# Edits of slots, of a queue's order and of one copy's engine in a fused kernel of attention and two pairs of layers

## The chip, the core and the metric

The kernel runs on one core of one Trainium2 chip. The time is the device time of that core in microseconds (us); the kernel before was timed in three runs, and the median stands for it. A profile of one further execution tells what each engine did. The engines are TensorE (PE in the rows, its weight loads PEld), VectorE (DVE), ScalarE (ACT), GpSimd (POOL) and SyncE (SP), which here only issues transfers. Each engine works through its own queue in order and waits at semaphores.

## The reference

Float32 inputs, float32 output, three stages one behind the other:

```python
# q, k, v: (4, 8, 576, 64); attention in a causal window of 64
scores = scale * np.matmul(q, k.transpose(0, 1, 3, 2))
scores = np.where((rel >= 0) & (rel < 64), scores, -1000000000.0)
attn = exp(scores - max); attn = attn / (sum + 1e-09)
x = (attn @ v) as (2304, 512)
# first pair of layers: w1, w2 (512, 1024), w3 (1024, 1024), w_out (1024, 512)
a = x @ w1; b = x @ w2
h = a * b @ w3
x = h @ w_out
# second pair: w_in (512, 2048), w_out (2048, 512)
h = x @ w_in
g = np.maximum(0.01 * h, h)
out = g @ w_out
```

## The kernel before

**Arithmetic.** Each matrix product is done in the fp32r type with numbers split in two: a high part (the number rounded by a copy) and a low part (the number less its high part). One product is three matmuls (L405, L406, L407: high by high, high by low, low by high). A split is one copy, on ScalarE, and one subtraction, on VectorE. `w3 @ w_out` is multiplied out first (16 slots, `wprod_slot`), so that the first pair of layers ends in one product with that matrix. The large products use seven block products P1 to P7 in place of eight (a Strassen-Winograd scheme), for which sums of blocks of the weights and of x are made on VectorE and GpSimd.

**Stages.** (1) The 16 slots of `w3 @ w_out`, from 6 us on, with the first 12 of 36 attention steps between them. (2) 12 rounds, r = 0 to 11, of 14 slots each: a round makes a and b for one pair of column blocks, and VectorE multiplies them to the blocks p11, p12, p21, p22 and their sums (`make_p11` and so on), which SyncE stores to memory (`store_p`, `store_p_late`). A chunk of x of 768 tokens serves four rounds. The other 24 attention steps lie between the slots of rounds 0 to 8. (3) y = p by the multiplied weights, (4) the product with w_in and the leaky maximum, (5) the product with w_out. Stages 3 to 5 run from about 290 us to the end.

**What sets the order.** Tables of slot numbers, by hand. A slot is one block product, six matmuls; `slot_of(r, m)` is slot m of round r (m = -1 is the first one of a round, for r > 0). From round 1 on a round's slots are P5, P2, P2, P1, P1, P5, P6, P6, P3, P7, P7, P3, P4, P4, each name twice, for the a and for the b half. In each engine's loop over the slots the tables say what is put into its queue at that slot:

- `AB_SUMS` (GpSimd): sums of a unit of weights, four operations (`fill_sums`, L777 to L782). Between them GpSimd has the softmax's multiplication by the reciprocal of the sums, one per attention step g (`normalize`, L770). TensorE turns its result (`turn`, L1685) in slot SCORES[g] + 8; GpSimd has it in slot SCORES[g] + 4. Steps 12, 13, 14 have SCORES 5, 8, 11.
- `AB_HI` (ScalarE, L830) and `AB_LO` (VectorE, L1193): a unit's high and low part, in two pieces of 768 and 1024 columns.
- `XS_HI_NEXT` (ScalarE, L867) and `XS_LO_NEXT` (VectorE, L1259, and the sums t1 to t4, of which t3 is L1274): the splits and sums of the next x chunk, in rounds 4 and 8.
- SyncE has a queue of its own. At a round's slot 3 it stores the p blocks of the round before, in three transfers (L588, L591, L597; before each it waits for VectorE), and in the slot behind a step's scores and values it loads q, k (L573) and v (L578) of the steps two further on.

**Waits that matter here.** P6 takes the PSUM bank that VectorE's c11 (`make_c11`, L1328) reads, so TensorE waits for c11 there. P2 of the next round takes the bank that `make_p21` (L1390) reads. c11 and p21 stand in VectorE's queue behind whatever the tables put ahead of them. `make_p11` (L1354), `p_sum1` (L1374) and `make_p21` wait until the store of the same staging block of the round before has landed. SyncE stands still while it waits: for a store to land (L543, L547 are loads into the place from which L553 stored), for VectorE or for TensorE.

**The start.** TensorE's first slot (`first_slot`) needs the high parts of piece 0 (of w3) and piece 1 (of w_out). ScalarE makes both (L818), one behind the other; VectorE makes the low parts (L1181).

## Time and profile before

| | |
|---|---|
| three runs | 733.32, 733.97 (median), 737.0 us |
| profiled execution, its own time | 732.78 us |
| its span, first to last instruction | 730.9 us |
| TensorE busy | 721.8 us (99%), 5032 matmuls |
| its weight loads | 697.3 us (95%) |
| VectorE busy | 530.2 us (73%) |
| ScalarE busy | 417.5 us (57%) |
| GpSimd busy | 101.2 us (14%), none behind the attention and the presums |
| granted TensorE clock | 1.00 throughout |
| memory traffic | 181.13 MB, 248 GB/s over the span |

A matmul's busy time in the trace is longer than the distance to the next one, since they overlap. So the idle time that the trace shows before a matmul understates what a wait costs: the distance between two starts is the better measure.

### The profile page before, as it was taken

To read this page: it belongs to the slowest core of one execution; us is meant where nothing else is said; L and a number is where in the kernel's file an instruction comes from. 1 tells how busy PE (TensorE), PEld (TensorE's weight loads), DVE (VectorE), ACT (ScalarE), POOL (GpSimd) and SP (SyncE) were. 2 spreads that over 40 slices of the span, in tenths; PEclk is the share of its full clock that TensorE was granted. 3 is DMA by queue.
4 is the path that set the end of the run, shared out by engine and by line. 5 is a ranking of instruction groups with operands and counts; after the bars stand their busy time and mean duration, and the time that the engine had idled before them with its cause. 6 is when DMAs were issued, how large, how long until landed. Compare 5 with 4: busy or idle time off the path is not lost.

```text
span 730.9 us, 13803 instructions
## 1 busy us (share of the span) xinstructions
PE 721.8 (99%) x5032; PEld 697.3 (95%) x5032; DVE 530.2 (73%) x833; ACT 417.5 (57%) x889; POOL 101.2 (14%) x122
## 2 busy tenths in 40 slices
PE   8999999999999999999999999999999999999998
PEld 7888899999899999999999999999999999999998
DVE  5988888797767679798778968669789655445452
ACT  5876677646564345656546656456677544544541
POOL 3433564413333110000000000000000000000000
DMA  9884677545654589988857988987996468778773
GB/s 324 296 300 164 208 233 239 190 163 183 197 172 172 184 300 393 313 279 322 296 178 291 323 281 295 359 285 248 377 375 244 130 181 241 206 215 232 207 202 116
DMA packets 96835, 181.13 MB, mean 248 GB/s; under 512 B 7936, under 2 KB 55680, under 8 KB 96768
## 3 DMA queue, kind: packets, MB, share of 16 engines
q1 hardware_dynamic: 90032, 166.62, 68.6%
q10 hardware_dynamic: 6736, 13.63, 5.2%
q8 instruction: 40, 0.66, 0.4%
q14 instruction: 27, 0.22, 0.1%
HBM read 111.80 MB, written 68.42 MB: 247 GB/s over the span
## 4 chain that ended last, share of the span: by engine, by line
PE 62%; ACT 0%; issue 0%; DVE 0%
PE acc L405 10%; PE acc L407 9%; PE acc L406 9%; PE ps_pair L405 5%; PE ps_pair L407 5%; PE ps_pair L406 5%; PE ps_more L407 3%; PE ps_more L405 3%; PE ps_values L405 3%; PE ps_values L407 3%; PE ps_more L406 3%; PE ps_values L406 3%; ACT arena L952 0%; DVE arena L1364 0%
## 5 line engine op out<-in xcount | busy, mean ns | idle before, releaser
L405 PE MATMUL acc<-parts,weights_a 128*128 128x384 f32 (+1 forms) x320 | 112.0, 350 | 0.9 <-DVE arena L1390 0.6
L407 PE MATMUL acc<-parts,weights_a 128*128 128x384 f32 (+1 forms) x320 | 109.5, 342 | 0.0
L405 PE MATMUL acc<-parts,weights_b 128*128 128x384 f32 x320 | 109.1, 341 | 0.3 <-DVE arena L1328 0.3
L406 PE MATMUL acc<-parts,weights_a 128*128 128x384 f32 (+1 forms) x320 | 109.3, 342 | 0.0
L407 PE MATMUL acc<-parts,weights_b 128*128 128x384 f32 x320 | 107.1, 335 | 0.0
L406 PE MATMUL acc<-parts,weights_b 128*128 128x384 f32 x320 | 107.0, 334 | 0.0
L1459 DVE TENSOR_TENSOR parts<-raw_c,parts 128x768 fp32r<-128x768 f32 x64 | 61.2, 958 | 60.2 <-ACT parts L957 60.1
L957 ACT ACTIVATE parts<-raw_c 128x768 fp32r<-128x768 f32 x64 | 54.0, 846 | 67.9 <-DMA raw_c<-g_between 65.5
L405 PEld LDWEIGHTS acc<-parts,weights_a 128*128 128x128 f32 x320 | 60.1, 188 | 5.2 <-issue 2.2
L840 ACT ACTIVATE arena<-arena,negmax 128x128 f32<-128x128 f32 (+1 forms) x144 | 55.2, 386 | 13.3 <-DVE negmax L1230 13.2
L405 PEld LDWEIGHTS acc<-parts,weights_b 128*128 128x128 f32 x320 | 60.1, 188 | 1.8 <-issue 1.2
L407 PEld LDWEIGHTS acc<-parts,weights_a 128*128 128x128 f32 x320 | 60.1, 188 | 1.7
L406 PEld LDWEIGHTS acc<-parts,weights_a 128*128 128x128 f32 x320 | 60.1, 188 | 1.3
L406 PEld LDWEIGHTS acc<-parts,weights_b 128*128 128x128 f32 x320 | 60.1, 188 | 0.0
L407 PEld LDWEIGHTS acc<-parts,weights_b 128*128 128x128 f32 x320 | 60.0, 188 | 0.0
L936 ACT ACTIVATE arena<-arena 128x384 f32<-128x384 f32 x72 | 35.9, 525 | 39.5 <-DVE arena L1328 17.6
L770 POOL TENSOR_TENSOR arena<-arena,rsum 128x512 f32<-128x512 f32 (+1 forms) x36 | 41.1, 1141 | 102.8 <-DVE rsum L1240 102.8
L911 ACT ACTIVATE parts<-arena 128x768 fp32r<-128x768 f32 x42 | 35.3, 848 | 33.9 <-PE ps_pair L407 11.5
L1400 DVE TENSOR_TENSOR parts<-arena,parts 128x768 fp32r<-128x768 f32 x42 | 39.7, 954 | 13.6 <-ACT parts L911 13.5
L1328 DVE TENSOR_TENSOR arena<-acc,arena 128x384 f32<-128x384 f32 x60 | 31.6, 552 | 17.2 <-PE acc L407 13.1
L405 PE MATMUL ps_pair<-parts,weights_b 128*128 128x384 f32 x120 | 40.1, 334 | 0.0
L406 PE MATMUL ps_pair<-parts,weights_b 128*128 128x384 f32 x120 | 40.1, 334 | 0.0
(212 smaller groups left out, 1761.9 us busy)
## 6 DMA issues: line engine op xcount, KB each, us to landing
g_between<-arena SPq DMA_DIRECT2D x75, 384.0 KB, 4.8
raw_c<-g_between SPq DMA_DIRECT2D x64, 384.0 KB, 3.4
arena<-p_between SPq DMA_DIRECT2D x42, 384.0 KB, 5.2
arena<-qk_steps SPq DMA_DIRECT2D x36, 384.0 KB, 5.0
arena<-v_steps SPq DMA_DIRECT2D x36, 256.0 KB, 3.8
p_between<-arena SPq DMA_DIRECT2D x24, 384.0 KB, 4.8
x_between<-arena ACTq DMA_DIRECT2D x21, 384.0 KB, 5.6
arena<-x_between SPq DMA_DIRECT2D x21, 384.0 KB, 5.6
```

The source lines that it names most:

```text
L405: eng.matmul(out_ap, w_hi, m_hi, start=start, stop=False, skip_group_check=resumed)
L406: eng.matmul(out_ap, w_hi, m_lo, start=False, stop=False, skip_group_check=resumed)
L407: return eng.matmul(out_ap, w_lo, m_hi, start=False, stop=stop, skip_group_check=resumed)
L770: pool.tensor_tensor(probs[g % 4][:, :, 0:w], probs[g % 4][:, :, 0:w], rsum[:, r * HP:(r + 1) * HP].unsqueeze(2).to_broadcast([P, HP, w]), ...
L840: act.activation(probs[g % 4][:, u, 0:w], probs[g % 4][:, u, 0:w], ACT.Exp, bias=negmax[:, r * HP + u:r * HP + u + 1], scale=1.0, accum_ou ...
L911: act.activation(block_places[k % NPROD][:, 0:BW], ty_raw[TY_SLOT[k]], ACT.Copy).then_inc(ty_hi, 1)
L936: act.activation(g, g, ACT.Prelu, alpha=SLOPE).then_inc(g_done[q], 1)
L957: act.activation(block_places[k % NPROD][:, 0:BW].rearrange("p (j t) -> p j t", j=2), t_source(k), ACT.Copy).then_inc(t_hi, 1)
L1328: dve.tensor_tensor(dest, bank(r, i, s)[:, 0:CT], p1_sb[:, s], ALU.add).then_inc(c11_done, 1)
L1400: dve.tensor_tensor(b[:, BW:2 * BW], ty_raw[TY_SLOT[k]], b[:, 0:BW].bitcast(F32), ALU.subtract).then_inc(ty_lo, 1)
L1459: dve.tensor_tensor(lo, t_source(k), hi.bitcast(F32), ALU.subtract).then_inc(t_lo, 1)
```

## The change

- `AB_SUMS`: the sums of unit 5 move from slot 10 to slot 13 of round 0.
- `AB_LO`: the low parts of (10, 1), (11, 0), (11, 1) each move to a later slot: from (10, 11) to (11, 1), from (11, 1) to (11, 4), from (11, 4) to (11, 5).
- `XS_HI_NEXT`: ScalarE's split of P7 moves from slot 2 to slot 3 of rounds 4 and 8. `XS_LO_NEXT`: the sum t3 moves from slot 0 to slot 2 of the same rounds.
- SyncE: where attention scores and values stand in a round's slot 3, the p stores of the round before go into slot 4. That is so in round 5 alone.
- The start: VectorE copies piece 1 to its high part; ScalarE splits piece 0 and goes on with piece 2. A new semaphore, `first_hi`, tells of the copy; the counts of `piece_hi` shift by one.

```diff
-AB_SUMS = {slot_of(0, 7): 4, slot_of(0, 10): 5, slot_of(1, 1): 6, slot_of(1, 4): 7}
+AB_SUMS = {slot_of(0, 7): 4, slot_of(0, 13): 5, slot_of(1, 1): 6, slot_of(1, 4): 7}
...
-         (10, 6): (10, 0), (10, 11): (10, 1), (11, 1): (11, 0), (11, 4): (11, 1)}
+         (10, 6): (10, 0), (11, 1): (10, 1), (11, 4): (11, 0), (11, 5): (11, 1)}
...
-XS_HI_NEXT = {1: P3, 2: P7, 7: P4}
+XS_HI_NEXT = {1: P3, 3: P7, 7: P4}
...
-XS_LO_NEXT = {-1: P6, 0: "t3", 3: P3, 4: P7, 5: "t4", 8: P4}
+XS_LO_NEXT = {-1: P6, 2: "t3", 3: P3, 4: P7, 5: "t4", 8: P4}
...
-                if r > 0 and m == 3:
+                if r > 0 and m == (4 if slot_of(r, 3) in VALUED.values() else 3):
                     store_p(r - 1)
                     store_p_late(r - 1)
...
-            for i in pieces_for(0):
-                split_piece(i)
+            split_piece(0)
...
             def split_piece(i):
-                dve.wait_ge(piece_hi, i + 1)
+                if i == 1:
+                    dve.wait_ge(first_hi, 1)
+                else:
+                    dve.wait_ge(piece_hi, max(i, 1))
...
+            dve.wait_ge(piece_in[1], 16)
+            dve.tensor_copy(piece_dest(1, 0), piece_raw[1]).then_inc(first_hi, 1)
             for i in pieces_for(0):
                 split_piece(i)
...
-                pe.wait_ge(piece_hi, 2)
+                pe.wait_ge(piece_hi, 1)
+                pe.wait_ge(first_hi, 1)
```

What this does to three of the queues follows. Line numbers of the changed kernel are one higher than before from L326 on, and on VectorE three higher.

GpSimd, rounds 0 and 1, before: multiplications of the attention steps (L770) and sums of units 4, 5 and 6 (four lines each, L777 to L782); the first L770 here is step 12's.

```order
L770 TENSOR_TENSOR arena<-arena,rsum 128x512
L777 TENSOR_TENSOR raw_b<-raw_b 128x256
L779 TENSOR_TENSOR raw_b<-raw_b 128x256
L780 TENSOR_TENSOR raw_b<-raw_b 128x256
L782 TENSOR_TENSOR raw_b<-raw_b 128x256
L770 TENSOR_TENSOR arena<-arena,rsum 128x512 x2
```

The same place in the changed kernel:

```order
L771 TENSOR_TENSOR arena<-arena,rsum 128x512 x2
L778 TENSOR_TENSOR raw_b<-raw_b 128x256
L780 TENSOR_TENSOR raw_b<-raw_b 128x256
L781 TENSOR_TENSOR raw_b<-raw_b 128x256
L783 TENSOR_TENSOR raw_b<-raw_b 128x256
L771 TENSOR_TENSOR arena<-arena,rsum 128x512
```

Step 13's multiplication now stands ahead of unit 5's sums, and step 14's behind them as before.

SyncE, round 5, before: a store of presums (L553), the stores of round 4's p blocks, then the loads of v and of q and k.

```order
L553 DMA weight_sums<-raw_a 512x1x128
L588 DMA p_between<-arena 128x3x384
L591 DMA p_between<-arena 128x2x384
L597 DMA p_between<-arena 128x2x384
L578 DMA arena<-v_steps 128x512 x2
L573 DMA arena<-qk_steps 128x768 x2
L543 DMA raw_a<-wsum_between 128x2x128
```

The same place in the changed kernel:

```order
L554 DMA weight_sums<-raw_a 512x1x128
L579 DMA arena<-v_steps 128x512 x2
L574 DMA arena<-qk_steps 128x768 x2
L589 DMA p_between<-arena 128x3x384
L592 DMA p_between<-arena 128x2x384
L598 DMA p_between<-arena 128x2x384
L544 DMA raw_a<-wsum_between 128x2x128
```

The four loads pass the three stores; nothing else of SyncE's queue moves.

VectorE, end of round 10 and start of round 11, before: p11 and p22 (L1354, L1360), the 1024-column low part of unit 10 (L1193), p21 (L1390), the other p blocks and sums (L1364 to L1395), the 768-column low part of unit 11, c11 (L1328).

```order
L1354 TENSOR_TENSOR arena<-arena 128x384
L1348 TENSOR_TENSOR arena<-acc,arena 128x384
L1360 TENSOR_TENSOR arena<-arena 128x384
L1193 TENSOR_TENSOR weights_b<-raw_b,weights_b 128x1024
L1390 TENSOR_TENSOR arena<-acc,arena 128x384
L1364 TENSOR_TENSOR arena<-arena 128x384
L1374 TENSOR_TENSOR arena<-arena 128x384
L1379 TENSOR_TENSOR arena<-arena 128x384
L1380 TENSOR_TENSOR arena<-arena 128x384
L1395 TENSOR_TENSOR arena<-arena 128x384
L1193 TENSOR_TENSOR weights_b<-raw_b,weights_b 128x768
L1328 TENSOR_TENSOR arena<-acc,arena 128x384 x2
```

The same place in the changed kernel:

```order
L1357 TENSOR_TENSOR arena<-arena 128x384
L1351 TENSOR_TENSOR arena<-acc,arena 128x384
L1363 TENSOR_TENSOR arena<-arena 128x384
L1393 TENSOR_TENSOR arena<-acc,arena 128x384
L1367 TENSOR_TENSOR arena<-arena 128x384
L1377 TENSOR_TENSOR arena<-arena 128x384
L1382 TENSOR_TENSOR arena<-arena 128x384
L1383 TENSOR_TENSOR arena<-arena 128x384
L1398 TENSOR_TENSOR arena<-arena 128x384
L1196 TENSOR_TENSOR weights_b<-raw_b,weights_b 128x1024
L1331 TENSOR_TENSOR arena<-acc,arena 128x384 x2
L1196 TENSOR_TENSOR weights_b<-raw_b,weights_b 128x768
```

p21 (L1393) has nothing of the weights ahead of it any more, and the 1024-column part has come between the p sums and c11, where the 768-column part was.

In rounds 4 and 8 VectorE's t3 comes behind the first of the two c11 instead of ahead of both. ScalarE's queue in rounds 4 and 8 is the same before and after: between slots 2 and 3 it has nothing past which the split of P7 could move.

## Rows read from the trace of the kernel before

**Rows 1.** Waits of PE, whole span: who for whom, us in total, times, longest.

```profile
...
PE ps_pair L1695 <- DMA arena<-qk_steps: 1.5, 1, 1.5
PE ps_more L1685 <- POOL arena L770: 1.1, 2, 0.9
...
PE acc L405 <- DVE arena L1390: 0.6, 1, 0.6
PE acc L405 <- DVE arena L1328: 0.5, 2, 0.3
```

**Rows 2.** Table by stretches: us, busy (x count) by engine, PEclk, DMA share, GB/s.

```profile
240.00:246.00 6.00, 6.00 (x36) 6.00 (x35) 4.44 (x9) 1.05 (x2) 2.56 (x4) 1.00 0.15 44
...
400.00:560.00 160.00, 160.00 (x920) 158.94 (x919) 123.22 (x206) 99.59 (x188) 0.00 (x0) 1.00 0.91 320
```

**Rows 3.** Timeline of the start: start us, us, engine, line, operation, [idle before <-releaser].

```profile
5.35 0.61 ACT L818 ACTIVATE parts<-arena 128x512 fp32r<-128x512 f32 x1
...
6.22 0.19 PEld L1725 LDWEIGHTS acc<-parts,weights_a 128*128 128x128 f32 x1
```

**Rows 4.** Timeline of POOL, 84 to 102 us.

```profile
89.97 1.35 POOL L770 TENSOR_TENSOR arena<-arena,rsum 128x512 f32<-128x512 f32 x1
...
98.18 0.74 POOL L782 TENSOR_TENSOR raw_b<-raw_b 128x256 f32<-128x256 f32 x1
99.27 1.93 POOL L770 TENSOR_TENSOR arena<-arena,rsum 128x512 f32<-128x512 f32 x1 [0.34 <-DVE rsum L1240]
```

**Rows 5.** Line L770 alone, 84 to 110 us: duration ns, min/median/max.

```profile
L770 POOL TENSOR_TENSOR arena<-arena,rsum x6: 1038/1280/1931, 84.9 to 108.4; 128x512 f32<-128x512 f32 x6
```

**Rows 6.** Timeline of DVE, 84 to 102 us.

```profile
88.18 0.18 DVE L1240 RECIPROCAL rsum<-sums_eps 128x4 f32<-128x4 f32 x1
...
90.53 1.21 DVE L1379 TENSOR_TENSOR arena<-arena 128x384 f32<-128x384 f32 x1
...
97.02 0.56 DVE L1328 TENSOR_TENSOR arena<-acc,arena 128x384 f32<-128x384 f32 x1 [0.56 <-PE acc L407]
...
99.10 1.20 DVE L1193 TENSOR_TENSOR weights_b<-raw_b,weights_b 128x1024 fp32r<-128x1024 f32 x1
```

**Rows 7.** Timeline of DVE, round 4.

```profile
154.99 0.95 DVE L1274 TENSOR_TENSOR arena<-arena 128x768 f32<-128x768 f32 x1
155.86 1.01 DVE L1328 TENSOR_TENSOR arena<-acc,arena 128x384 f32<-128x384 f32 x2
```

**Rows 8.** Timeline of PE, round 4.

```profile
155.96 0.34 PE L407 MATMUL acc<-parts,weights_a 128*128 128x384 f32 x1
156.55 0.41 PE L405 MATMUL acc<-parts,weights_a 128*128 128x384 f32 x1 [0.25 <-DVE arena L1328]
```

**Rows 9.** Timeline of SP's issues, round 5.

```profile
174.68 0.57 SPq L588 DMA_DIRECT2D p_between<-arena  x1
...
179.40 1.00 SPq L573 DMA_DIRECT2D arena<-qk_steps  x2
```

**Rows 10.** Timeline of DVE, round 5, p11's product.

```profile
183.53 0.67 DVE L1354 TENSOR_TENSOR arena<-arena 128x384 f32<-128x384 f32 x1
```

**Rows 11.** Timeline of DVE, end of round 10 and round 11.

```profile
273.78 0.80 DVE L1354 TENSOR_TENSOR arena<-arena 128x384 f32<-128x384 f32 x1 [1.86 <-DMA p_between<-arena]
...
275.43 1.21 DVE L1193 TENSOR_TENSOR weights_b<-raw_b,weights_b 128x1024 fp32r<-128x1024 f32 x1
276.57 0.54 DVE L1390 TENSOR_TENSOR arena<-acc,arena 128x384 f32<-128x384 f32 x1
...
280.81 1.01 DVE L1328 TENSOR_TENSOR arena<-acc,arena 128x384 f32<-128x384 f32 x2
```

**Rows 12.** Timeline of PE, round 11's second P2 and first P6.

```profile
277.17 0.44 PE L405 MATMUL acc<-parts,weights_a 128*128 128x384 f32 x1 [0.64 <-DVE arena L1390]
...
281.46 0.40 PE L405 MATMUL acc<-parts,weights_a 128*128 128x384 f32 x1
```

**Rows 13.** Line L597 alone, its one issue (270.44 us): time to landing.

```profile
DMA to landing us min/median/max: 5.2/5.2/5.2
```

1 line of the change is left out of this document (added).

## The prediction

> **What bounds the kernel now.** I read the waits of TensorE first, then the table by stretches, then the timeline of each engine around each wait. TensorE is the bound: from 400 to 560 us it is busy all 160.00 us with 920 matmuls, one every 0.174 us, at the full clock [rows 2]. So the end moves only by what is taken from, or put into, TensorE's own waits, and whatever it gains at one place it can lose at the next wait whose releaser did not move with it. Behind the start there are four such places [rows 1]: 1.5 us of idle time for a load of q and k, 1.1 us in two waits for GpSimd's multiplication L770, 0.6 for p21 (L1390), 0.5 in two waits for c11 (L1328). A matmul's record is 0.34 us long though the next follows after 0.174, so the idle time is too small: in round 4 the starts 155.96 and 156.55 lie 0.59 apart, and 0.59 - 0.17 = 0.42 is lost where the row shows 0.25 idle [rows 8]. By the same reckoning (idle plus 0.17; plus 0.26 where attention's short matmuls run ahead of the wait) the places are worth 1.8 (q and k), 1.1 and 0.3 (L770), 0.8 (p21) and twice 0.4 (c11): 4.8 us in all.
>
> **The start: taken at 0, bounds -0.1 to +0.1.** The first matmul waits for ScalarE's second split, done at 5.96. The second needs piece 0's low part, whose weights load at 6.22, right behind VectorE's subtraction [rows 3]. The change lets the first matmul start up to 0.4 us sooner, but the second still waits for the subtraction, so about 0.1 is left. On the other side VectorE's new copy stands ahead of that subtraction. The trace has no copy from SBUF on VectorE; ScalarE's takes 0.61 for the same shape [rows 3]. At 0.6 the subtraction starts some 0.15 late and the gain turns into a loss of 0.1. I take 0, between the two.
>
> The Trainium skill (VectorE: DVE Perf Modes, Mode 2×_2P) says that a copy of float32 from SBUF to SBUF uses both read ports and runs at two elements a cycle. No row here shows it. By it the copy would be done before ScalarE's first split, and the term would be -0.1.
>
> **Unit 5's sums behind step 13's multiplication: taken at +0.5 (a loss), bounds -0.3 to +1.1.** GpSimd multiplies step 13 at 89.97, straight behind unit 5's sums [rows 4], though the reciprocals are there at 88.36 [rows 6]. After the change it starts at 88.4 and, at the undisturbed 1.04 us [rows 5], ends at 89.5. TensorE is ready for it at 90.3 (91.37 less the 1.1), so this wait goes. What is late next is step 15's multiplication, and it is not helped. The sums (four operations of 0.74, as L782 in [rows 4]) now run from 89.5, where VectorE has four operations in a row with two operands in SBUF (L1364, L1374, L1379, L1380). These disturb each other: L1379 took 1.21 us beside a multiplication of 1.35 us and ended 0.42 behind its end; the shape takes 0.55 alone [rows 4, 6]. Multiplication 15 started in the middle of L1193, took 1.93 instead of 1.04 and ended 0.90 behind L1193's end [rows 4, 6]. So whoever comes second waits for the other to finish. Stepped through with these distances (VectorE ends 0.42 behind a GpSimd operation, GpSimd's small ones 0.60 behind a VectorE one), the sums alternate with L1364, L1374, L1379 and L1380, and end at about 93.6, and VectorE is d = 0.75 us later behind them than before. Further on:
> - Multiplication 14 ends at 95.9, TensorE wants it at about 96.3: no wait.
> - VectorE's 0.56 idle before 97.02 [rows 6] goes, since TensorE is 1.1 ahead. Reciprocals 15, just ahead of the multiplication's start at 99.27 [rows 4], come at 99.2 - 0.65 + 0.75 = 99.3 (0.65 is the idle time and the 0.09 by which queued operations overlap).
> - Unit 6's sums end at 98.92 + 0.75 = 99.67. Before, their last (L782, to 98.92) was over when L1193 started at 99.10; now L1193 comes up at 99.20 and waits until 99.67, so it ends at 100.75.
> - Multiplication 15 ends 0.90 later, at 101.65, against 101.20 before. TensorE, there at 99.9, waits 1.8 us.
>
> So 1.1 us gained at step 13 comes back as 1.8 instead of 0.3 at step 15: the net is 101.65 - 101.20 = +0.45 us. In general it is d - 0.3. With d = 0 it is a gain of 0.3; with d = 1.4 (VectorE losing at all four operations and once more) a loss of 1.1.
>
> The Trainium skill (SBUF — State Buffer, Who interferes with whom) says that a VectorE instruction with two SBUF inputs and a GpSimd one that reads SBUF exclude each other, the later one blocked until the first is finished. The trace agrees: 1.93 for 1.04 beside L1193, 1.21 for 0.55 beside the multiplication. Without exclusion the term would be -0.3 to -1.1.
>
> **t3 behind c11: round 4 -0.4, bounds -0.4 to -0.3; round 8 in the term for round 11.** t3 takes 0.95 us, and c11's pair starts behind it at 155.86 [rows 7]. Ahead of t3 the first c11 ends 0.9 sooner, at 155.5, and TensorE wants it at 155.96 + 0.17 = 156.1: no wait. The second c11 stays at 156.87; its P6 starts over 1.0 later than the first, from 157.2. t3 itself comes 0.46 later, and ScalarE's split of P7 waits for it. VectorE needs that split second behind the pair, at 156.87 + 0.95 less overlap, about 157.7; it is done at about 157.4 even if ScalarE took as long as VectorE's 0.95 for this shape. ScalarE's order does not change, so the edit of `XS_HI_NEXT` is worth nothing.
>
> **Round 5's stores behind the loads: taken at -1.8, bounds -1.8 to -1.4.** SyncE issues three stores from 174.68 on, and q and k only at 179.40 to 180.40 [rows 9]; the second load landed just before TensorE went on, at 186.2. With the stores behind, the loads issue from 174.7 on, some 2.5 us sooner, and have 1.3 MB less ahead of them, which at 320 GB/s [rows 2] is 4 us. TensorE wants them at 184.4: no wait. What is late next: round 5's p11 product needs the first store landed. With loads ahead it is issued at about 177.0 and has as much ahead of it as the second load of v had before, so it lands near 182.4; p11's product stands at 183.53 [rows 10]. That leaves 1.1 us. The other two stores are wanted over 5 us later.
>
> **Round 8's t3 and the three splits: together -0.7, bounds -1.2 to -0.4.** Before, they cost 0.4 (c11 of round 8) and 0.8 (p21). p21 went at 276.57 behind the 1024-column split of 1.21 us; without it VectorE could start it at 275.43 [rows 11]. But ahead of both VectorE had stood 1.86 us for a store to land, until 273.78 [rows 11]: here the store is the releaser, and TensorE's 0.4 from round 8 is lost again. And p21 itself needs the third store: issued at 270.44, landed 5.2 later, at 275.6 [rows 13]. So p21 runs from 275.7 to 276.25 and the second P2 starts at 276.3, 0.9 sooner than 277.17 [rows 12]. Then the split moved behind the p sums is 1.21 long where the 0.95 one stood: c11, which started at 280.81 with p21 at 276.57 [rows 11], comes at 280.81 - 0.87 + 0.26 = 280.2 and ends at 280.75. TensorE's P6, 281.46 before [rows 12], starts at 280.8: 0.7 sooner. If the stores come earlier the whole 1.2 is possible.
>
> From there on no wait is in TensorE's rows. The first use of what came from the crowded stretch 250 to 300 us still has its transfers moving with the rest, shifted by all but the last term, so only 0.7 is asked of their reserve.
>
> **The sum.** 0 + 0.45 - 0.4 - 1.8 - 0.7 = -2.45. The profiled execution's own time is 732.78 us, the span of 730.9 and 1.9 around it; 732.78 - 2.45 = 730.3. The timed runs lay 0.5 (the lowest) to 1.2 (the median, 733.97) above the profiled one, so I add 0.8: 731.1 us.
>
> **Rivals.**
> - *Unit 5's move pays in full.* For it: the wait at step 13 is the second largest. Against: [rows 4, 6] at step 15, where multiplication 15 already ended late. Then its term is -1.1, the sum -4.0, the time 729.6.
> - *The store wait at 273.7 does not move with TensorE.* Then all that was gained before is lost there, as in the term for round 8, and only 0.7 is left: 732.9. For it: VectorE idles 1.86 for that landing. Against: from 240 to 246 us the transfers stand at 0.15 [rows 2], so the crowded stretch starts anew from a queue that waits for the engines.
> - *Slower: the stores of round 4's p land late.* p11 of round 5 is at the head of VectorE's queue; behind it are c12, the masks, the multiplications' reciprocals. From a landing at 183.53 on, each us late is a us for TensorE's banks; the other terms are eaten up at 2.45 us more, a landing at 186, and at 189.7, 12.7 us behind its issue, the kernel is 3.7 us slower. The one time to landing in the rows is 5.2 [rows 13], well under half of that. A landing at 187 gives 732.78 + 1.0 + 0.8 = 734.6.
> - *The edit of P7's split* changes no queue: no case of its own.
>
> **Chances.** My forecast (731.1; its own range 730.0 to 732.4) 0.67, full pay 0.17, the fixed store wait 0.11, slower 0.05. The bounds of the terms sum to -3.8 and -0.9, so 729.8 to 732.7 with 0.8 added; the first rival with 1.2 in round 11 reaches 729.1, the second with its term at 0.4 reaches 733.2: range 729.2 to 733.2. Half a per cent, about what a measurement of this kernel tells from no change, is 3.7 us, so faster means under 730.3. The full-pay case is there, and a part of mine where d is near 0 and round 11 gives 1.2: faster 0.27. Slower than 737.6: 0.03. Same: 0.70.
>
> **What would show it.** In TensorE's waits of the changed kernel: no wait for q and k near 184; none near 156 and 236; one for L770 near 100 to 101, with 1.5 us idle or more, and multiplication 15 ending at 101.3 or later; VectorE idle about 1.9 us for a store near 272 and a wait of TensorE for L1390's successor of some 0.2; a small one for c11 in round 11. The first matmul starts near 5.6, the second near 6.2. It is wrong if step 15 is turned before 100.5, if a wait of over 0.5 us stands between 157 and 270, or if TensorE waits at all behind 300.

## The result, and the profile after

The changed kernel takes 731.34 us (median of 8 runs, 729.93 to 732.79), the kernel before, on the same chip beside it, 735.03 us (8 runs). The ratio is 0.9961, with a 95% interval of 0.9946 to 0.9976: faster by 0.4%, which is less than the half per cent taken here as the line. In a second series it was 731.65 us against 734.12, ratio 0.9968 (0.9956 to 0.9979). The profiled execution took 730.89 us, its span is 728.8 us; before they were 732.78 and 730.9. So the size of the change depends on what is compared: -3.7 us by the medians of the first series, -2.5 by those of the second, -1.9 by the two profiled executions. The profiled execution of the kernel before, from which the prediction was worked out and with which everything below is compared, was quicker than each of its eight timed runs (lowest 733.32).

The waits of TensorE in the changed kernel behind the start, columns as in [rows 1]:

```profile
PE ps_more L1690 <- POOL arena L771: 1.5, 1, 1.5
...
PE acc L406 <- ACT arena L899: 0.2, 1, 0.2
```

All line numbers are higher by 1 to 6 in this file: L770 is now L771, L782 is L783, L1193 is L1196, L1328 is L1331, L1354 is L1357, L1390 is L1393, L1695 is L1700. The wait for q and k is gone, the ones for c11 and p21 too (down to excesses that this view leaves out), and of the two for the multiplication one is left, longer.

To see where the time went I compare the starts of TensorE's matmuls one by one: both kernels issue the same 5032 in the same order, so the n-th start of one less the n-th of the other is the lead at that place. A negative number means that the changed kernel is ahead.

| place (time in the kernel before) | lead before it | behind it | change |
|---|---|---|---|
| first slots, from 6 us to 20.3 | 0 | -0.27 | -0.3 |
| up to 90 us | -0.27 | -0.36 | -0.1 |
| step 13's turn, 91.4 | -0.36 | -1.43 | -1.1 |
| step 15's turn, 101.2 | -1.43 | +0.03 | +1.5 |
| c11 of round 4, 156.5 | +0.03 | -0.38 | -0.4 |
| start of round 5, 172.3 | -0.38 | -0.25 | +0.1 |
| q and k in round 5, 186.2 | -0.25 | -1.96 | -1.7 |
| c11 of round 8, 236.7 | -1.96 | -2.42 | -0.5 |
| round 9, 255.5 to 266 | -2.42 | -1.79 | +0.6 |
| round 11, second P2, 277.2 | -1.79 | -2.70 | -0.9 |
| round 11, first P6, 281.5 | -2.70 | -2.47 | +0.2 |
| second stage, 306.5 and 389.8 | -2.47 | -2.12 | +0.35 |
| end | -2.12 | -2.06 | +0.1 |

The rows behind it. First the attention's two turns: the timeline of VectorE, GpSimd and TensorE in the changed kernel (start, duration, engine, line, operation, in brackets the idle time before and who ended it).

```profile
88.46 1.03 DVE L1367 TENSOR_TENSOR arena<-arena 128x384 f32<-128x384 f32 x1
89.58 0.92 DVE L1377 TENSOR_TENSOR arena<-arena 128x384 f32<-128x384 f32 x1
90.61 0.91 DVE L1382 TENSOR_TENSOR arena<-arena 128x384 f32<-128x384 f32 x1
91.44 1.09 DVE L1383 TENSOR_TENSOR arena<-arena 128x384 f32<-128x384 f32 x1
...
98.68 0.18 DVE L1243 RECIPROCAL rsum<-sums_eps 128x4 f32<-128x4 f32 x1
98.78 3.27 DVE L1196 TENSOR_TENSOR weights_b<-raw_b,weights_b 128x1024 fp32r<-128x1024 f32 x2
...
88.03 1.04 POOL L771 TENSOR_TENSOR arena<-arena,rsum 128x512 f32<-128x512 f32 x1 [2.19 <-DVE rsum L1243]
92.19 0.93 POOL L783 TENSOR_TENSOR raw_b<-raw_b 128x256 f32<-128x256 f32 x1
...
99.20 2.03 POOL L771 TENSOR_TENSOR arena<-arena,rsum 128x512 f32<-128x512 f32 x1
...
101.28 0.66 PE L1690 MATMUL ps_more<-ident,arena 128*128 128x128 f32 x4 [1.53 <-POOL arena L771]
```

Step 13's multiplication starts at 88.03 instead of 89.97 [rows 4], and no wait stands before its turn at 89.94. Unit 5's sums end at 93.1 (92.19 + 0.93). VectorE's four operations with both operands in SBUF (L1367, L1377, L1382, L1383) take 1.03, 0.92, 0.91 and 1.09 us beside them. In the kernel before only the last of unit 5's sums and the multiplication lay beside them, and the first and the fourth had their 0.55; the third, 1.21 us, is L1379 in [rows 6]:

```profile
88.86 0.55 DVE L1364 TENSOR_TENSOR arena<-arena 128x384 f32<-128x384 f32 x1
89.50 0.92 DVE L1374 TENSOR_TENSOR arena<-arena 128x384 f32<-128x384 f32 x1
...
91.66 0.55 DVE L1380 TENSOR_TENSOR arena<-arena 128x384 f32<-128x384 f32 x1
```

So the four together take some 0.7 us more. They end at 92.53 instead of 92.20, 0.3 us later by the clock and 0.7 when the 0.36 is counted by which everything is earlier by then. The reciprocals of step 15 are out at 98.9, but unit 6's sums hold GpSimd until 99.2, and then the multiplication takes 2.03 us beside the splits. TensorE stands for 1.5 us.

Round 4 and round 5 of the changed kernel, VectorE, then SyncE's issues, then VectorE again:

```profile
155.03 0.55 DVE L1331 TENSOR_TENSOR arena<-acc,arena 128x384 f32<-128x384 f32 x1
155.50 0.95 DVE L1277 TENSOR_TENSOR arena<-arena 128x768 f32<-128x768 f32 x1
...
175.53 0.92 SPq L574 DMA_DIRECT2D arena<-qk_steps  x2
176.54 0.38 SPq L589 DMA_DIRECT2D p_between<-arena  x1
...
183.28 0.69 DVE L1357 TENSOR_TENSOR arena<-arena 128x384 f32<-128x384 f32 x1
```

The first c11 stands ahead of t3 and is over at 155.6. q and k are asked for at 175.53 instead of 179.40 [rows 9], the stores from 176.54 on, and p11's product starts at 183.28 without an idle time in its row, as before at 183.53 [rows 10].

Rounds 9 to 11 and the stage behind them, ScalarE, then VectorE, then TensorE, then ScalarE:

```profile
252.10 0.85 ACT L831 ACTIVATE weights_b<-raw_b 128x768 fp32r<-128x768 f32 x1 [1.48 <-DMA raw_b<-weight_sums]
...
256.67 0.56 DVE L1357 TENSOR_TENSOR arena<-arena 128x384 f32<-128x384 f32 x1 [1.33 <-DMA p_between<-arena]
...
271.66 0.84 DVE L1357 TENSOR_TENSOR arena<-arena 128x384 f32<-128x384 f32 x1 [1.52 <-DMA p_between<-arena]
273.86 0.56 DVE L1393 TENSOR_TENSOR arena<-acc,arena 128x384 f32<-128x384 f32 x1 [0.43 <-DMA p_between<-arena]
278.38 1.01 DVE L1331 TENSOR_TENSOR arena<-acc,arena 128x384 f32<-128x384 f32 x2
...
278.98 0.44 PE L406 MATMUL acc<-parts,weights_a 128*128 128x384 f32 x1
...
298.87 0.84 ACT L912 ACTIVATE parts<-arena 128x768 fp32r<-128x768 f32 x1 [4.17 <-DMA arena<-p_between]
```

In this stretch ScalarE and VectorE, for which TensorE waits, stand for transfers themselves: ScalarE at 252.10, which costs TensorE 0.4 us at 253.4, and VectorE at 256.67, which costs it 0.3 from 260 to 264. The store wait of [rows 11] has moved with TensorE: 271.66 instead of 273.78, where TensorE is 1.8 us ahead. p21 (L1393) waits only for its own store's landing, and c11, which was taken to come at 280.2 in the old time, comes at 278.38.

### The profile page after: what moved, and what is told of

It is laid out like the page before. It is cut to its first block, busy times and chain, and to the rows that moved or that the text cites. A ratio compares the mean times of both kernels' runs of the same rounds, so it can differ in the third digit from the quotient of the medians.

```text
span 728.8 us, 13804 instructions
## 1 busy us (share of the span) xinstructions
PE 722.2 (99%) x5032; PEld 697.9 (96%) x5032; DVE 530.9 (73%) x834; ACT 416.7 (57%) x888; POOL 101.8 (14%) x122
## 4 chain that ended last, share of the span: by engine, by line
PE 61%; DVE 0%; issue 0%; ACT 0%; DVEq 0%
PE acc L406 10%; PE acc L408 9%; PE acc L407 9%; PE ps_pair L406 5%; PE ps_pair L408 5%; PE ps_pair L407 5%; PE ps_more L408 3%; PE ps_values L408 3%; PE ps_more L406 3%; PE ps_values L406 3%; PE ps_more L407 3%; PE ps_values L407 3%; DVE weights_b L1196 0%; DVE arena L1377 0%; DVE arena L1382 0%
## 5 line engine op out<-in xcount | busy, mean ns | idle before, releaser
L771 POOL TENSOR_TENSOR arena<-arena,rsum 128x512 f32<-128x512 f32 (+1 forms) x36 | 40.9, 1137 | 100.7 <-DVE rsum L1243 100.7
L1331 DVE TENSOR_TENSOR arena<-acc,arena 128x384 f32<-128x384 f32 x60 | 31.7, 552 | 17.6 <-PE acc L408 13.1
```

The source lines that it names most:

```text
L771: pool.tensor_tensor(probs[g % 4][:, :, 0:w], probs[g % 4][:, :, 0:w], rsum[:, r * HP:(r + 1) * HP].unsqueeze(2).to_broadcast([P, HP, w]), ...
L1331: dve.tensor_tensor(dest, bank(r, i, s)[:, 0:CT], p1_sb[:, s], ALU.add).then_inc(c11_done, 1)
```

## The experiments

A single time says little here: the kernel before by itself lay between 731.5 and 735.6 us in 13 runs of one series. Most of the kernels below were executed once, so they are judged by the leads at the places, each against the same one profile of the kernel before.

**The stores of round 5 alone.** Before, with

```
-                if r > 0 and m == 3:
+                if r > 0 and m == (4 if slot_of(r, 3) in VALUED.values() else 3):
```

> The kernel before with round 5's stores behind its loads alone. My theory: the 1.8 us wait for q and k near 184 is gone, no other wait comes before 230; the p store lands before VectorE's p11 product wants it. TensorE stands 1.8 us sooner from 186 on; little of it is lost behind. Rival (the store wait near 273 does not move with TensorE): the wait for p21 near 277 grows from 0.8 to 2.6 and the end does not move.

732.66 us, against 733.5 of the kernel before in this series. The wait for q and k is gone: the lead goes from +0.17 to -1.53 there, so this edit pays 1.7 us, and nothing of it is lost before 250 us. But at the end only 0.12 is left. 0.7 us goes at 261 us (back to -1.53 at 277), and 1.4 us at 306 us. ScalarE's rows and TensorE's:

```profile
300.99 0.85 ACT L911 ACTIVATE parts<-arena 128x768 fp32r<-128x768 f32 x1 [5.48 <-DMA arena<-p_between]
...
305.63 0.86 ACT L898 ACTIVATE arena<-ps_pair 128x384 f32<-128x384 f32 x2
...
306.26 0.41 PE L405 MATMUL ps_pair<-parts,weights_b 128*128 128x384 f32 x1 [1.24 <-ACT arena L898]
```

ScalarE stands for 5.48 us for the load of the last p blocks, until 300.99, then has 4.6 us of splits and copies in its queue, and only then the copy of a product that frees the bank TensorE wants. The same two rows of the kernel before:

```profile
300.22 0.85 ACT L911 ACTIVATE parts<-arena 128x768 fp32r<-128x768 f32 x1 [3.07 <-DMA arena<-p_between]
...
304.86 0.86 ACT L898 ACTIVATE arena<-ps_pair 128x384 f32<-128x384 f32 x2
```

There the first copy of the pair was over at 305.35, and TensorE, which starts 0.14 behind a copy that it waits for, took it up at 306.50 without a wait: a reserve of 1.0 us. With TensorE 1.65 ahead and the landing 0.77 later, 1.4 us are missing.

**Unit 5's sums alone.** Before, with

```
-AB_SUMS = {slot_of(0, 7): 4, slot_of(0, 10): 5, ...
+AB_SUMS = {slot_of(0, 7): 4, slot_of(0, 13): 5, ...
```

> The kernel before with the sums of unit 5 at slot 13 alone. My theory: the wait at step 13 (1.1 us) is gone, the one at step 15 is 1.6 to 1.9 us instead of 0.3, and from step 15 on TensorE stands 0.3 to 0.5 us later than before. Rival (the move pays in full): 1.1 us sooner, the wait at step 15 still 0.3. Everything behind 102 us is shifted by that and otherwise as before.

734.18 us. At step 13 the lead grows by 1.09, at step 15 it falls by 1.46: a net loss of 0.37, as in the changed kernel (0.39). Later places take the rest: the lead goes from -0.13 at 186 us to +1.40 at the end, with 0.5 lost from 261 to 266 us and 0.8 won at 277, 1.07 lost at 306.5 and 0.6 at 389.8, where VectorE had stood for the landing of a store of y. None of these places is touched by the edit.

**The tail's tables alone.** Before, with t3 at slot 2 and the three splits moved:

```
-XS_LO_NEXT = {-1: P6, 0: "t3", ...
+XS_LO_NEXT = {-1: P6, 2: "t3", ...
-         (10, 6): (10, 0), (10, 11): (10, 1), (11, 1): (11, 0), (11, 4): (11, 1)}
+         (10, 6): (10, 0), (11, 1): (10, 1), (11, 4): (11, 0), (11, 5): (11, 1)}
```

> The kernel before with t3 behind the first c11 (rounds 4 and 8) and the three splits alone. My theory: 0.4 sooner at 156, 0.4 more at 236, then TensorE waits 0.3 for p21 because VectorE still stands for a store until about 273, and 0.2 for c11 in round 11; from the two together (round 8 and the splits) 0.5 to 0.7 is left, in all 0.9 to 1.1 us sooner. Rival: the splits pay in full, 0.4 + 0.4 + 0.8 = 1.6 us sooner, with no wait of VectorE for the store.

735.33 us, of which 2.0 come from the first slots, which this edit does not touch (see the last section). From there on the lead changes by -0.5 at round 4's c11, of which 0.4 is lost again at 164 and 171 us, by -0.2 at 186, -0.5 at round 8's c11, +1.1 between 261 and 266 us, -0.9 at 277, +0.4 at 306, +0.3 at 389 and +0.4 at 719. Neither c11 is waited for any more, but little is left: from 90 to 282 us the lead moves by -0.6, where 0.9 to 1.1 was expected. What round 8 gave is lost at the next store, as the prediction had it; only that the place is round 9's store, not round 10's. This store is asked for behind a stretch of some 5 us in which SyncE's queue stands for GpSimd's sums, and round 8's gain does not move it: it is asked for at 252.39 here and at 250.49 in the kernel before, 1.9 us apart, the distance that TensorE had until round 8's c11, and not the 1.4 that it had from there on.

From 186 to 282 us, round 8 and all that the splits give, the sum is -0.3 to -0.4. That alone does not show that the splits pay: over the same stretch the kernels that leave these tables as they were have -0.1 (the stores alone, the start alone), -0.2 (the one of ScalarE's queue) and -0.3 (the sums alone).

**The start alone.** The changed kernel with all else undone (the copy on VectorE, `first_hi`).

> The kernel before with the new start alone. My theory: the first matmul starts 0.4 us behind the landing of piece 0 instead of 1.2, the second still waits for VectorE's low part of piece 0, so at step 2's matmuls (from the second slot on) TensorE stands 0 to 0.1 us sooner behind the same landing; whatever more the changed kernel showed (0.3 to 0.4 us from 20 to 90 us) came with earlier landings, and this kernel shows it only if its pieces land as early again. Rival: the start itself gives the 0.3 to 0.4 us; then it shows here with landings as late as before. All later waits as before: 1.8 (q, k), 1.1 and 0.3 (L770), 0.8 (p21), twice 0.4 (c11).

733.86 us. The first matmul starts 1.0 us earlier, the lead is still -0.6 at 7 us, and at 20.3 us it is +0.03: nothing is left. In the changed kernel the first rows are

```profile
3.86 0.63 ACT L819 ACTIVATE weights_a<-arena 128x512 fp32r<-128x512 f32 x1 [0.43 <-DMA arena<-w_tiles]
4.04 0.43 DVE L1466 CAST parts<-arena 128x512 fp32r<-128x512 f32 x1 [2.91 <-DMA arena<-wo_tiles]
4.96 0.77 PE L1728 MATMUL acc<-parts,weights_a 128*128 128x512 f32 x1
5.53 0.53 PE L1731 MATMUL acc<-parts,weights_a 128*128 128x512 f32 x1
```

VectorE's copy takes 0.43 us, not the 0.6 of ScalarE's, and is done when ScalarE's split is (4.47 and 4.49): the case of the term's lower bound. The rule of the Trainium skill (VectorE: DVE Perf Modes, Mode 2×_2P), two elements a cycle for such a copy, fits: VectorE's subtraction of the same 512 columns takes 0.69.

But pieces land up to 1 us earlier or later from run to run: ScalarE's first split starts at 4.82 in the kernel before, 3.86 in the changed one, 4.24 in this experiment and 4.21 in the one of ScalarE's queue below, which has the old start. What the edit is worth is therefore not settled by one run. At 60 us the lead lies between -0.7 and 0.0 in the nine kernels that have the new start, and between -0.3 and +0.4 in three that have the old one (a fourth, the tail's, is the case of the last section). This run lost 0.5 more in two small waits for q and k, won 0.85 at 186 and 0.5 at 277, and ended at +0.94 by waits at 262, 306, 389 and 719 us.

**All but the sums, and sums that read nothing.** Two kernels to tell why step 15 is late. In the one, unit 5's sums stand ahead of step 13's multiplication again. In the other the four sums are left out for this unit alone, and a constant is written in their place:

```
-                pool.tensor_tensor(s1, a21, a22, ALU.add).then_inc(w12_s1, 1)
+                    pool.memset(s1, 0.0).then_inc(w12_s1, 1)
```

and likewise for the other three.

> The changed kernel with unit 5's sums put back ahead of step 13's multiplication; everything else of the change stays. Mine (the move of the sums costs 0.4 us where it stands, by exclusion of VectorE and GpSimd): TensorE waits again for step 13's multiplication (0.9 us idle) and the idle at step 15 falls from 1.5 to 0.2 us; TensorE's start of the stretch at 103 us is 0.3 to 0.5 us earlier than in the changed kernel, and the time is 0 to 0.5 us shorter than its 730.9, since later waits may take some of it back. Rival (the move pays 0.3 to 1.1 us and the loss of 1.5 at step 15 comes from something else of the change): idle 1.5 us at step 15 stays, and the stretch at 103 us starts 0.9 us or more later than in the changed kernel. Second question, on what stands at 306 us: if the round trip of the last p store and its load is set by the transfers and not by TensorE, it again takes between 7.5 and 10 us from the store's issue (it took 7.6, 8.7 and 10.0 us in three runs), and the wait for ScalarE's copy near 304 us is between 0.1 and 1.2 us, whichever.

> The changed kernel, where unit 5's four sums on GpSimd are fills with a constant of the same width, so that GpSimd writes the same places but reads nothing from SBUF; unit 5's weights are thus not computed. Mine (VectorE's operations with two operands in SBUF and GpSimd's that read SBUF hold each other up, and this makes VectorE 0.7 us late behind unit 5's sums): VectorE's L1367, L1377, L1382 and L1383 near 88.5 to 91.5 take 0.55 us each instead of 1.03, 0.92, 0.91 and 1.09, and TensorE's idle for step 15's multiplication falls from 1.5 us to 0.8 or less. Rival (VectorE is late because GpSimd's writes or the order of the work hold it, whatever GpSimd reads): these four stay at 0.9 us or more and the idle at step 15 at 1.3 to 1.7 us.

The first: 731.6 us. Step 15's turn has 0.2 us of idle again, step 13's 0.9, and across both the lead does not change (-0.01), where the changed kernel's falls by 0.39: the move costs 0.4 us. The 0.3 to 0.5 us by which the stretch at 103 us was to come earlier are not there (0.06), since this run had lost 0.3 at 20 us and 0.4 at 29, at low parts of the weights. Behind 306 us its lead is -1.8 against -2.3: it lost 1.2 at 261 us, where the changed kernel lost 0.2 there and 0.4 at 255. Its round trip of the last p store and load took 9.0 us (issued 290.25, landed 299.26). The second: 729.98 us, with these rows of VectorE, GpSimd and TensorE:

```profile
89.47 0.56 DVE L1385 TENSOR_TENSOR arena<-arena 128x384 f32<-128x384 f32 x1
90.13 0.56 DVE L1390 TENSOR_TENSOR arena<-arena 128x384 f32<-128x384 f32 x1
90.61 0.55 DVE L1391 TENSOR_TENSOR arena<-arena 128x384 f32<-128x384 f32 x1
...
89.27 0.31 POOL L781 MEMSET raw_b<- 128x256 f32 x1
89.53 0.32 POOL L782 MEMSET raw_b<- 128x256 f32 x1
...
100.17 0.55 PE L1698 MATMUL ps_more<-ident,arena 128*128 128x128 f32 x3 [0.68 <-POOL arena L771]
```

The last three operations are at 0.55 us again, TensorE's idle is 0.68 instead of 1.53, and the turn comes 1.1 us earlier (1.0 without what the start gave). So GpSimd's sums are what held VectorE, and their reads rather than their writes: the operation from 89.47 to 90.03 lies beside fills for nearly all its time and is at full speed. It is the only one that does; the fills are also shorter than the sums, 0.31 against 0.74, and are over at 90.21, so the last two had GpSimd idle for nearly all their time. The first of the four, beside the multiplication, still took 1.03. The trace agrees with the Trainium skill (SBUF — State Buffer, Who interferes with whom), which says that a VectorE instruction with two SBUF inputs contends with a GpSimd instruction that reads SBUF and not with one that only writes it.

**ScalarE's queue at 306 us.** The stores' edit, and one more: ScalarE's 1024-column split ahead of its two copies goes behind them.

```
-Y_HI = {10: (12, 0), 12: (12, 1), 15: (13, 0),
+Y_HI = {10: (12, 0), 13: (12, 1), 15: (13, 0),
-Y_LO = {11: (12, 0), 13: (12, 1), 16: (13, 0),
+Y_LO = {11: (12, 0), 14: (12, 1), 16: (13, 0),
```

> Before with two edits: the stores of round 5 behind the loads, and ScalarE's split of 1024 columns that stood ahead of its two copies near 305 us put one step later, behind them (VectorE's half of it moves one step too). Mine (what ate the stores' gain is ScalarE's queue: it waits for the load of the last p blocks, then has 4.7 us of work ahead of the copy for which TensorE waits): the wait for q and k at 184 us is gone, the copy comes 0.95 us sooner behind the landing, TensorE's wait near 306 us is 0.3 us or less instead of 1.2, and the profiled span is 729.2 to 730.0 us, 0.9 to 1.7 us below the 730.9 before. Rival (the wait is moved by the landing itself or comes back behind the copy, as for VectorE's low part of the same unit): TensorE still waits 0.8 us or more between 304 and 312 us, and the span stays at 730.3 to 730.9.

731.69 us, span 729.8. ScalarE:

```profile
300.16 0.85 ACT L911 ACTIVATE parts<-arena 128x768 fp32r<-128x768 f32 x1 [4.56 <-DMA arena<-p_between]
...
303.86 0.87 ACT L898 ACTIVATE arena<-ps_pair 128x384 f32<-128x384 f32 x2
```

The copy starts 3.7 us behind the landing instead of 4.6. No wait is left at 306 us; 0.2 comes back at 315 for VectorE. At 277 both kernels have the same lead (-1.53), behind 315 this one has -1.33, the other -0.17. Part of this is a landing that came 0.8 us earlier: without the edit the copy would have been done at 305.3, with TensorE there at 304.95, a loss of some 0.5 instead of 1.4 (an estimate from these rows).

**A first try at a better kernel.** The changed kernel with unit 6's and 7's sums moved from slots 1 and 4 of round 1 to slots 4 and 13, a load of sums of round 9 behind its stores, one split of round 9 a slot later, and the edit above.

> The changed kernel with four more edits: unit 6's sums go from slot 1 to slot 4 of round 1 and unit 7's from slot 4 to slot 13, so that GpSimd is free when step 15's multiplication comes; round 9's load of the sums of one unit is asked for behind the stores of p; the first weight split of round 9 goes one slot later on both engines; and ScalarE's 1024-column split near 303 us goes behind its two copies. Mine: no wait of TensorE over 0.4 us for step 15's multiplication (1.5 before), the wait near 253 us (0.2) gone, near 304 us none over 0.3; span 727.0 to 728.3 against 728.8 of the changed kernel, ratio to the kernel before 0.992 to 0.995. Rival (what is won at step 15 is lost at the waits behind, for q and k at 184 us, for transfers between 250 and 306 us, or at 388 us for VectorE's c22): the span stays at 728.5 to 729.3 and the ratio at 0.996.

732.31 us, ratio 0.9982 (0.9970 to 0.9994), against 0.9961 and 0.9968 of the changed kernel: no better than it, and by its profile, which ends at a lead of -0.44 against -2.06, worse. My expectation failed twice. Step 15's multiplication, with GpSimd free, starts at 99.26, with the reciprocals, and again takes 1.93 us beside VectorE's split: TensorE's idle is 1.2. And unit 7's sums in their new place meet the same four operations of the next round, VectorE comes to c11 at 120.34 and TensorE waits 1.2 us more for it:

```profile
115.83 1.09 DVE L1383 TENSOR_TENSOR arena<-arena 128x384 f32<-128x384 f32 x1
...
116.46 1.04 POOL L781 TENSOR_TENSOR raw_b<-raw_b 128x256 f32<-128x256 f32 x1
```

Both times the moved sums of GpSimd landed on VectorE operations of that kind. So I moved VectorE's instead.

**VectorE's splits away from step 15.**

```
-AB_LO: (1, 1): (4, 0), (1, 4): (4, 1), (1, 5): (5, 0), (1, 11): (5, 1),
+AB_LO: (1, 1): (4, 0), (1, 6): (4, 1), (1, 7): (5, 0), (1, 11): (5, 1),
```

> The changed kernel with VectorE's two low parts of units 4 and 5 (1024 and 768 columns, L1196) moved from right behind step 15's reciprocals to two and two slots later, behind the reciprocals of step 16. Mine (GpSimd's multiplication of step 15 takes 2.03 us instead of 1.04 because these splits read two operands in SBUF beside it): it takes 1.04 to 1.3 us, starts near 99.2 and is over by 100.6 instead of 101.2; TensorE's idle for it falls from 1.5 to between 0.4 and 0.9 us, and its stretch at 103 us starts 0.6 to 1.0 us earlier. The moved splits meet step 16's multiplication instead, near 103 us, where TensorE has 1.5 us of reserve: no new wait over 0.3 us before 125 us. What later waits leave of it: span 727.9 to 728.8. Rival (the multiplication is long for its own reason, the four steps' data): it stays at 1.9 us or more and the idle at 1.3 to 1.7.

730.69 us, span 728.6. VectorE and GpSimd:

```profile
99.17 0.68 DVE L1228 SCALAR_TENSOR_TENSOR arena<-ps_pair,arena 128x512 f32<-128x512 f32 x1
...
99.60 1.03 POOL L771 TENSOR_TENSOR arena<-arena,rsum 128x512 f32<-128x512 f32 x1
```

The multiplication takes 1.03 instead of 2.03, TensorE's idle is 0.6 instead of 1.5, and nothing more is lost up to 170 us. L1228 reads PSUM and one operand in SBUF; the multiplication, whose first 0.24 us lie beside it, loses nothing. The lead at 186 us is -2.54, against -1.96; behind 306 us it is the same in both to 0.1 (-2.2 and -2.3): 1.1 went from 261 to 266 us, and 0.4 at 306.

**Fewer bytes ahead of the stores of p.** The second unit of rounds 9 and 10 is loaded behind the stores.

```
-AB_LOAD: (9, -1): (8, 9), (10, -1): (10, 11), (11, 8): (12, 13)}
+AB_LOAD: (9, -1): (8,), (9, 3): (9,), (10, -1): (10,), (10, 3): (11,), (11, 8): (12, 13)}
```

> The changed kernel with the loads of the second unit of rounds 9 and 10 (three transfers each, 0.9 MB) asked for behind that round's stores of p instead of ahead of them. Mine (what TensorE gains before 250 us is taken back at 261 us because the store of p lands on the time of the full transfer queue, 8.0 to 8.6 us behind its issue against 7.35 in the kernel before, and VectorE's work in place on p waits for it): the store issued near 248 us lands in 5 to 6.5 us, VectorE no longer idles over 0.5 us for it near 255 us, TensorE loses nothing between 258 and 263 us against the kernel before (0.2 to 0.8 us in five runs), and the 0.9 MB are there in time, near 260 us; the last round's store and load, whose queue this does not touch, still take 7.5 to 10 us and leave a wait of 0.1 to 1.2 us near 304. Span 728.0 to 728.8. Rival (the landing is late because SyncE's queue is late, or the moved loads are late for the splits): a wait of TensorE over 0.4 us between 255 and 290 us, span 728.8 or more.

732.64 us, span 730.6. The half of it that was about the stores held; the loads were late, as the rival had it. VectorE, ScalarE and TensorE:

```profile
254.43 0.55 DVE L1357 TENSOR_TENSOR arena<-arena 128x384 f32<-128x384 f32 x1
...
257.75 0.84 ACT L831 ACTIVATE weights_b<-raw_b 128x768 fp32r<-128x768 f32 x1 [4.60 <-DMA raw_b<-weight_sums]
...
259.03 0.44 PE L406 MATMUL acc<-parts,weights_a 128*128 128x384 f32 x1 [0.94 <-ACT arena L904]
```

The store issued at 246.95 lands 6.4 us later and is no longer waited for at 254.43. But ScalarE's next split waits for the moved load until 257.75, and behind it stands the copy L904 that TensorE wants: 0.9 us here and 1.6 in round 10.

**The version from these.** The changed kernel with VectorE's splits moved, round 9's second unit loaded behind the stores and split three slots later on ScalarE (its first low part a slot later on VectorE), and ScalarE's split behind its copies; and the changed kernel once more beside it. The table entries for the second of these:

```
-AB_LOAD: (9, -1): (8, 9),
+AB_LOAD: (9, -1): (8,), (9, 3): (9,),
-AB_HI:   (9, 9): (9, 0), (9, 11): (9, 1),
+AB_HI:   (9, 12): (9, 0), (10, 1): (9, 1),
```

> The changed kernel with three more edits: VectorE's two low parts in round 1 two slots later (gave 0.9 us at step 15 in the run before), the second unit of round 9 loaded behind that round's stores of p and split three slots later on ScalarE (so that the late landing, 257.7 us in the run before, no longer holds ScalarE's copy for which TensorE waited 1.6 us), and ScalarE's 1024-column split near 303 us behind its two copies. Round 10 stays as in the changed kernel. Mine: TensorE's idle for step 15 0.6 us, no wait over 0.3 us between 250 and 263 us, none over 0.3 us near 304; against the kernel before it stands 2.8 to 3.4 us ahead at 262 us and 2.3 to 3.2 us at the end; span 727.7 to 728.6, ratio 0.993 to 0.997. Rival (the round trip of the last store and its load sets where TensorE stands at 306 us, whatever was gained ahead of it): the lead at 315 us is again 2.0 to 2.3 us as in the changed kernel (2.3 at 306), with a wait of 0.4 us or more between 304 and 316 us, and span 728.6 or more.

> The changed kernel itself once more, beside the kernel before and the version above on one chip. Mine: ratio 0.995 to 0.998; of its waits, those for step 15 (1.5 us idle) and none for q and k come again, while those that hang on a landing (near 253, 261 and 304 us) differ by up to 1 us from its first profile, and the lead over the kernel before at 315 us is between 1.5 and 2.5 us (2.3 in the first). Rival (all its small waits are set by the order of the work and not by landings): each comes again within 0.1 us.

729.97 us, ratio 0.9947 (0.9928 to 0.9965), against 731.65 us and 0.9968 (0.9956 to 0.9979) of the changed kernel on the same chip: half a per cent faster than the kernel before, and its median 1.7 us below the changed kernel's. The intervals of the two ratios overlap. Run by run, five of its six times (729.22 to 730.77) lie below the lowest of the changed kernel's nine (731.14), and the sixth is 731.41, so it is very likely the faster of the two. Its waits and those of the changed kernel's second profile:

```profile
PE ps_more L1690 <- POOL arena L771: 0.6, 1, 0.6
PE acc L406 <- DVE weights_a L1462: 0.4, 1, 0.4
...
```

```profile
PE ps_more L1690 <- POOL arena L771: 1.6, 1, 1.6
...
PE ps_pair L406 <- DVE arena L1341: 0.8, 1, 0.8
```

In the new version nothing is lost between 237 and 273 us or at 306 us. Round 9's first store lands 5.7 us behind its issue. The lead at 315 us is -3.2, at the end -2.7, since 0.7 goes at 719. The changed kernel's second profile has the wait for step 15 as in its first, but none at 253, 0.6 us of excess at 261 (0.1 in the first), and one that no other profile has at this size, 0.9 us of excess at 520, behind a store that took 9.4 us to land (issued 510.26):

```profile
519.77 1.02 DVE L1341 TENSOR_TENSOR arena<-ps_pair,arena 128x384 f32<-128x384 f32 x2 [1.72 <-DMA g_between<-arena]
```

So in these two executions the waits that hang on the order of the engines come again to 0.1 us, those that hang on a landing do not.

## Why the prediction held in its sum, and where its steps missed

731.1 us was forecast and 731.34 measured. The closeness of the two times is in part luck. The sum of the steps was -2.45, and the profiled execution moved by -1.9 (own time) or -2.1 (span). The 0.8 us that were added on top came from three timed runs of the kernel before. The median of eight runs of it lies 2.2 us above its profiled execution, that of the changed kernel 0.5 above its own, so by the medians the change is -3.7. Between the two profiled executions the kernel gained 0.55 less than was worked out, and what was added on top was 0.35 too much for the changed kernel; most of the two cancels. By its steps:

- **Unit 5's sums, +0.45:** +0.39 in the changed kernel, +0.37 alone, 0.4 when undone. The mechanism is shown: the wait at step 13 goes, VectorE is 0.7 late behind the sums (0.75 was worked out), unit 6's sums end at 99.3 (99.67), the multiplication at 101.2 (101.65, with TensorE 0.4 us earlier as a whole). TensorE stands idle for 1.5 us.
- **t3 in round 4, -0.4:** -0.4 at c11 in the changed kernel and alone, and 0.5 with the matmul behind it; of this 0.2 is lost again by the start of round 5 in the changed kernel, and 0.4 with the edit alone. **Round 5's stores, -1.8:** -1.7, in the changed kernel and alone; p11's product did not become late.
- **The start, 0:** -0.3 in this profile, 0.0 when done alone, and not settled to better than some 0.3. The lead of the first matmuls (4.96 and 5.53 us, where 5.6 and 6.2 were said) is in part a landing that came 1 us earlier. A part is the edit: with the first split at 4.24 and the new start the second matmul comes at 5.65, with the split at 4.21 and the old start at 6.00.
- **Round 8's t3 and the splits, -0.7:** this is the term that was mis-sized: -0.51 from 186 to 282 us here, -0.31 alone. P2 gains 0.9, the number that was worked out, but not for that reason alone. With the stores alone and with the sums alone, where the 1024-column split still stands ahead of p21, the wait at 277 is gone too: VectorE stood 0.64 and 1.06 us for the store, where it had stood 1.86. In the changed kernel it stood 1.52. So 0.3 of the 0.9 is the landing and some 0.5 the split (an estimate: with the split of 1.21 us ahead of it p21 would have started at about 274.5 instead of 273.86). The first P6 was to come at 280.8, which less the lead of 1.96 is 278.84; it came at 278.98, since c11 began 0.14 later than worked out (278.38 for 280.2 less 1.96). Round 8's 0.46 is lost again, but not at round 10's store, where the prediction put it: 0.4 us goes by ScalarE's wait for a load at 252.10, which the prediction did not have, and 0.3 at round 9's store.
- **"From there on no wait is in TensorE's rows":** the step that failed. It was said to be wrong "if TensorE waits at all behind 300", and it does: 0.2 us at 304 and 0.2 at 388 here, 1.4 at 306 in the run with the stores alone. The reason given was that the transfers move with the rest. Their issues do. Round 11's first store of p is issued as much earlier or later than in the kernel before as TensorE is ahead or behind, to 0.02 us, in all 13 other traces. What does not repeat is the time from this issue to the landing of the load behind it: 7.6 us in the kernel before, 8.7 in the changed one, and 8.8 to 10.0 in the eleven other runs that have the same transfers there. Round 9's first store took 7.35 us to land in the kernel before, and 8.0 to 8.7 in the eleven runs that waited for it. The reserve of ScalarE's copy was 1.0 us in the profile that was read, and that profile's two landings are the shortest of all with the same transfers. One profile was taken for the kernel, where it was one draw of its landings.
- **The full-pay rival** is ruled out by the sums alone (+0.37). **The rival in which the store wait of round 10 stays put** did not come: 271.66 against 273.78, where TensorE was 1.8 us ahead.

Did a gain of TensorE bring these losses upon itself? At 306 us it did not. With ScalarE's queue there as it was, the loss is the round trip (from that issue to that landing) less 8.6 us (7.6 and the reserve of 1.0), to 0.1 us, wherever TensorE stands:

| kernel | lead ahead of 306 us | round trip | loss at 306 us |
|---|---|---|---|
| changed kernel | -2.5 | 8.7 | 0.1 |
| tail alone | +1.4 | 9.0 | 0.3 |
| all but the sums | -2.3 | 9.0 | 0.4 |
| start alone | -0.5 | 9.1 | 0.4 |
| sums alone | -0.4 | 9.7 | 1.1 |
| stores alone | -1.7 | 10.0 | 1.4 |

At 261 us likewise the tail alone, 1.4 us behind the kernel before, lost 1.1, and the sums alone, 0.1 ahead, lost 0.5. So the profile of the kernel before was a lucky one, and against it a kernel loses here whatever its edits are. What makes one round trip 7.6 and another 10.0 us is open. It does not grow with the lead: 8.8 at a lead of -3.6.

Three readings of the changed kernel's own rows missed as well: VectorE stood 1.52 us for the store near 272, not 1.9; TensorE did not wait for p21; and multiplication 15 ended at 101.23, just ahead of the 101.3 that was named.

## What to carry to other kernels

Follow a gain through every place at which an engine waits for a landing, even one that TensorE does not wait for now. Here the issues moved with the gain, but the time to landing of the same transfers differed by up to 2.4 us from one execution to another, so a reserve of 1.0 us read from one profile was no reserve. Take several profiles of the kernel before, and compare their medians, before you put a later wait at nothing or charge it to an edit. Room behind a landing can be made: an operation less between it and what TensorE wants, or fewer bytes ahead of the store (round 9's first store landed in 5.7 us instead of 8.0). With VectorE's splits moved as well, that made 731.65 into 729.97 us here. Where VectorE and GpSimd hold each other up, look which of the two has a place free of the other: moving GpSimd's sums lost 0.4 us at one place and 1.2 at another, moving VectorE's splits took 0.9 us off a wait.

## What was not expected of the hardware

Fills of GpSimd (0.31 us for 256 columns) and an operation of VectorE with two operands in SBUF ran beside each other at full speed (0.56), while GpSimd's sums and the same operations take 0.9 to 1.1 each. VectorE's mask L1228, with one operand in PSUM and one in SBUF, costs GpSimd nothing: the sum at 97.37 in the kernel before, most of which lies beside it, takes the undisturbed 0.74, and the multiplication in the run with VectorE's splits moved 1.03.

TensorE's first product runs at either of its two levels, by the run. In the tail's experiment:

```profile
5.80 0.79 PE L1722 MATMUL acc<-parts,weights_a 128*128 128x512 f32 x1 [0.50 <-ACT parts L818]
6.39 0.63 PE L1725 MATMUL acc<-parts,weights_a 128*128 128x512 f32 x1
6.82 0.63 PE L1722 MATMUL acc<-parts,weights_a 128*128 128x512 f32 x1
```

512 columns every 0.43 us is 1.2 GHz, and it stays so to 10.7 us, which costs 2.0 us; in the kernel before the same matmuls follow every 0.23 us (the level of 2.4 GHz) from the second on, and in the changed kernel from the third. The granted clock that the profile gives for 5 to 9 us is 1.00 in all three. In the tail's run and in the kernel before the engine had been busy with the short matmuls on `ident` until about 5.3 and stood for 0.5 and 0.7 us. What decides it is open, and it is larger than the edit of the start.
